# First group of a three-stage kernel: keys loaded with times in partitions and multiplied by a PSUM table, in place of PE transposes

## What was changed

The change does five things. The keys of the first four items are also loaded undecayed with times in partitions (`first_n`, 128 x 512 float32 each, 256 KB), and DVE multiplies each by a table in PSUM (`decay_first_k`); the four PE transposes of keys and their ACT copies go. The table is `pow_kr` of the keys, transposed by PE into bank 1 of `y_ps` ahead of the first scores; the transpose of `k_wide` moves there too, into bank 0, and its ACT copy ahead of `first_fill`. The two `keep_warm(2)` around the first scores and after `first_keys(2)` go. The third weight block is loaded ahead of items 4 and 5. In `W1_STEPS`, the blocks (OUT, 2) and (IN, 5) change places.

```diff
@@ -46,7 +46,7 @@
 IN, OUT = 0, 1
 
 W1_FIRST = [(IN, 0), (IN, 1), (OUT, 0), (IN, 2), (IN, 3)]
-W1_STEPS = {1: [(OUT, 1), (IN, 4)], 2: [(IN, 5)], 3: [(OUT, 2), (OUT, 3), (IN, 6)], 5: [(OUT, 4), (IN, 7), (OUT, 5)],
+W1_STEPS = {1: [(OUT, 1), (IN, 4)], 2: [(OUT, 2)], 3: [(IN, 5), (OUT, 3), (IN, 6)], 5: [(OUT, 4), (IN, 7), (OUT, 5)],
             7: [(OUT, 6), (OUT, 7)]}
 W1_ORDER = W1_FIRST + [x for _v in sorted(W1_STEPS) for x in W1_STEPS[_v]]
 
...
@@ -232,7 +229,8 @@
                                                      sem("w2_done"))
         product_done, own_ps, own_done = sem("product_done"), sem("own_ps"), sem("own_done")
         first_diag, odd_diag = sem("first_diag"), sem("odd_diag")
-        first_k_ps, first_k_done, first_out_ps = sem("first_k_ps"), sem("first_k_done"), sem("first_out_ps")
+        k_table_ps, first_k_done, first_out_ps = sem("k_table_ps"), sem("first_k_done"), sem("first_out_ps")
+        k_in = [sem(f"k_in{i}") for i in range(PER)]
         early_T, late_T, rk_done, rku_done, k_done = (sem("early_T"), sem("late_T"), sem("rk_done"), sem("rku_done"),
                                                       sem("k_done"))
         diag_sum, diag_done, scores_ps, scores_done = sem("diag_sum"), sem("filled"), sem("scores_ps"), sem("scores_done")
@@ -313,6 +311,9 @@
 
             def load_first_v(n):
                 sp.dma_start(buf(n)[:, T_COLS + WIDE:E_COLS], first_v[n]).then_inc(n_in[n], 16)
+
+            def load_first_n(n):
+                sp.dma_start(first_k(n), first_n[n]).then_inc(k_in[n], 16)
 
             def load_T(n):
                 i, _ = loads_of(n)
@@ -355,9 +356,11 @@
             load_first_T(3)
             load_first_v(2)
             load_first_v(3)
+            for n in range(PER):
+                load_first_n(n)
+            load_weights(2)
             load_chunk(4)
             load_chunk(5)
-            load_weights(2)
             sp.wait_ge(first_out_ps, 3)
             sp.dma_start(u_all, u.partition_broadcast(128)).then_inc(u_in, 16)
             for j in range(3, len(W1_FIRST) + W_BUFS - 1):
@@ -680,7 +683,7 @@
                 else:
                     pe.wait_ge(own_done, n)
                 for a in range(PAIRS):
-                    m = nc.tensor.matmul(y_ps[:, 0, 2 * a:2 * a + 2], kr_product[n % 2][:, a * ITEM:(a + 1) * ITEM],
+                    m = nc.tensor.matmul(h_ps[:, 0, 2 * a:2 * a + 2], kr_product[n % 2][:, a * ITEM:(a + 1) * ITEM],
                                          u_side[:, a, :], start=True, stop=True, skip_group_check=True)
                 m.then_inc(own_ps, 1)
 
@@ -694,16 +697,6 @@
                         m = nc.tensor.matmul(work_banks(n)[:, hh, p * ITEM:(p + 1) * ITEM], kr_T(n)[heads_rows(hh), 0, p, :],
                                              kr_T(n)[heads_rows(hh), 1, p, :], start=True, stop=True, skip_group_check=True)
                 m.then_inc(scores_ps, 1)
-
-            def first_keys(n):
-
-                if n == PER - 1:
-                    pe.wait_ge(own_done, PER)
-                elif n >= 1:
-                    pe.wait_ge(first_k_done, n)
-                for p in range(PAIRS):
-                    m = nc.tensor.transpose(first_k_ps_bank(n)[:, p * ITEM:(p + 1) * ITEM], kr_T(n)[:, 0, p, :], ident)
-                m.then_inc(first_k_ps, 1)
 
             def first_main(n):
 
@@ -827,7 +820,7 @@
                 if V < UNITS or ALL <= V < ALL + UNITS:
                     w_ready(pe, layer, IN, unit)
                 if V == 0:
-                    pe.wait_ge(first_k_done, PER - 1)
+                    pe.wait_ge(own_done, PER)
                 elif V == 1:
                     pe.wait_ge(first_k_done, PER)
                     pe.wait_ge(k_pow_done, 1)
@@ -886,29 +879,28 @@
             first_own(0)
             keep_warm(3)
             first_own(1)
-            keep_warm(2)
+
+            pe.wait_ge(table_done, 1)
+            for p in range(PAIRS):
+                m = nc.tensor.transpose(y_ps[:, 1, p * ITEM:(p + 1) * ITEM], pow_kr[:, 0, p, :], ident)
+            m.then_inc(k_table_ps, 1)
+            pe.wait_ge(k_wide_done, 1)
+            for p in range(PAIRS):
+                m = nc.tensor.transpose(y_ps[:, 0, p * ITEM:(p + 1) * ITEM], k_wide[:, p, :], ident)
+            m.then_inc(k_pow_ps, 1)
             first_item_scores(0)
-            first_keys(0)
             first_item_scores(1)
             first_main(0)
             first_own(2)
             first_main(1)
-            first_keys(1)
             first_states(0)
             first_own(3)
             first_states(1)
             first_item_scores(2)
-            first_keys(2)
-            keep_warm(2)
             first_item_scores(3)
-            pe.wait_ge(k_wide_done, 1)
-            for p in range(PAIRS):
-                m = nc.tensor.transpose(y_ps[:, 1, p * ITEM:(p + 1) * ITEM], k_wide[:, p, :], ident)
-            m.then_inc(k_pow_ps, 1)
             first_main(2)
             first_main(3)
             first_product(0, half=0)
-            first_keys(3)
             first_states(2)
             first_product(0, half=1)
             first_states(3)
@@ -936,7 +928,7 @@
                 act.wait_ge(own_ps, n + 1)
                 if n == 3:
                     act.wait_ge(odd_diag, 1)
-                act.activation(own[:, n % 2, :], y_ps[:, 0, 0:H], ACT.Copy).then_inc(own_done, 1)
+                act.activation(own[:, n % 2, :], h_ps[:, 0, 0:H], ACT.Copy).then_inc(own_done, 1)
 
             def first_fill(n, hh):
 
@@ -947,10 +939,6 @@
                     m = act.activation(first_scores[n % 2][:, hh, p, :], ident, ACT.Copy,
                                        scale=own[:, n % 2, 2 * p + hh:2 * p + hh + 1])
                 m.then_inc(first_diag, 1)
-
-            def first_keys(n):
-                act.wait_ge(first_k_ps, n + 1)
-                act.activation(first_k(n), first_k_ps_bank(n), ACT.Copy).then_inc(first_k_done, 1)
 
             def first_x_hi(n):
                 act.wait_ge(first_out_ps, n + 1)
@@ -1016,28 +1004,24 @@
                     act.dma_start(out[:, :, g * GROUP:(g + 1) * GROUP], y_sb).then_inc(out_stored, 16)
 
             first_own(0)
+            act.wait_ge(pow_done, 1)
+            act.activation(k_wide.rearrange("p a (b t) -> p a b t", t=C),
+                           pow_chunk[:, 0].unsqueeze(2).to_broadcast([128, PAIRS, 2, C]), ACT.Copy).then_inc(k_wide_done, 1)
             first_fill(0, 0)
             first_fill(0, 1)
             first_own(1)
             weight_hi(0)
-            first_keys(0)
-            act.wait_ge(pow_done, 1)
-            act.activation(k_wide.rearrange("p a (b t) -> p a b t", t=C),
-                           pow_chunk[:, 0].unsqueeze(2).to_broadcast([128, PAIRS, 2, C]), ACT.Copy).then_inc(k_wide_done, 1)
             first_x_hi(0)
             first_own(2)
             first_fill(2, 0)
             first_x_hi(1)
-            first_keys(1)
             first_fill(2, 1)
             first_own(3)
-            first_keys(2)
             weight_hi(1)
             first_x_hi(2)
             first_x_hi(3)
-            first_keys(3)
             act.wait_ge(k_pow_ps, 1)
-            act.activation(k_pow, y_ps[:, 1, :].rearrange("p (h d) -> p h d", d=PAD)[:, :, 0:D], ACT.Copy)\
+            act.activation(k_pow, y_ps[:, 0, :].rearrange("p (h d) -> p h d", d=PAD)[:, :, 0:D], ACT.Copy)\
                .then_inc(k_pow_done, 1)
             for j in range(2, len(W1_FIRST) - 1):
                 weight_hi(j)
@@ -1135,12 +1119,17 @@
                 else:
                     last = chain(op)
             dve.wait_ge(power_step, last)
-            chain(dve.tensor_tensor(first_decay, state_decay[:, :], top, ALU.mult))
+            dve.tensor_tensor(first_decay, state_decay[:, :], top, ALU.mult).then_inc(table_done, 1)
 
             def decay_first(n):
                 t = buf(n)[:, 0:T_COLS]
                 dve.wait_ge(product_done, n + 1)
                 dve.tensor_tensor(t, t, pow_kr[:, :, :, :].rearrange("p i a t -> p (i a t)"), ALU.mult).then_inc(early_T, 1)
+
+            def decay_first_k(n):
+                dve.wait_ge(k_in[n], 16)
+                dve.wait_ge(k_table_ps, 1)
+                dve.tensor_tensor(first_k(n), y_ps[:, 1, :], first_k(n), ALU.mult).then_inc(first_k_done, 1)
 
             def mask_first(n):
                 if n % 2:
@@ -1245,16 +1234,20 @@
             mask_first(0)
             mask_first(1)
             decay_first(2)
+            decay_first_k(0)
             first_x_lo(0)
+            decay_first_k(1)
             first_x_lo(1)
-            dve.wait_ge(power_step, steps[0])
+            dve.wait_ge(table_done, 1)
             dve.wait_ge(state_zeroed, 1)
             first_state_of(0)
             decay_first(3)
             first_state_of(1)
+            decay_first_k(2)
             mask_first(2)
             mask_first(3)
             first_x_lo(2)
+            decay_first_k(3)
             first_x_lo(3)
             weight_lo(1)
```

(9 more changed lines are left out.)

## What the kernel has to compute

```python
# attention: batch 4, heads 8, S 768, D 48
for t in range(S):
    kt, vt, rt = (k[:, :, t], v[:, :, t], r[:, :, t])
    cur = np.einsum('bhd,bhe->bhde', u[None] * kt, vt)
    y[:, :, t] = np.einsum('bhd,bhde->bhe', rt, state + cur)
    state = w[None, :, :, None] * state + np.einsum('bhd,bhe->bhde', kt, vt)
# x = y as (3072, 384)
h = x @ w_in                              # 384 -> 2048
g = h * np.tanh(log1p(exp(h)))
x = g @ w_out                             # 2048 -> 384
h = x @ w_in2
g = np.where(h > 0.0, h, np.exp(np.minimum(h, 0.0)) - 1.0)
out = g @ w_out2
```

## Where the time went without the edit

| what | value |
|---|---|
| time, median of 3 | 866.85 us (866.63 to 867.14) |
| profiled execution: its own time / its span | 866.2 us / 864.7 us |
| granted TensorE clock, mean | 1.0 |
| busy: PE / PE weight loads / DVE / ACT / POOL | 858.7 / 710.9 / 508.0 / 379.9 / 177.6 us |
| chain that ended last | PE 95%, DVE 2%, ACT 1%, DMA 1% |

### One profiled run, no edit

One profiled execution on the slowest core, in us unless ns is written; L12 is line 12 of the kernel. 1 busy time (PEld: TensorE's weight loads), 2 busy tenths in 40 slices (PEclk: granted clock), 3 DMA queues, 4 the chain that ended last, 5 costly groups with the idle time before them and its releaser, 6 DMA issues.

```text
span 864.7 us, 14238 instructions
## 1 busy us (share of the span) xinstructions
PE 858.7 (99%) x6269; PEld 710.9 (82%) x6269; DVE 508.0 (59%) x518; ACT 379.9 (44%) x398; POOL 177.6 (21%) x116
## 2 busy tenths in 40 slices
PE   9999999999999999999999999999999999999998
PEld 7878888888888888888888888888888888888886
DVE  6798777765677775554359554554554554454443
ACT  5687765556666656666797221121121120220211
POOL 3762334433233342200236300000000000000000
PEclk9999999999999999999999999999999999999999
DMA  5654332222123212202223110000110000100100
GB/s 222 199 162 131 131 120 84 63 72 80 53 67 139 61 63 89 64 2 83 75 90 111 72 36 1 37 37 0 37 37 1 36 1 1 37 0 1 38 1 37
DMA packets 19058, 55.57 MB, mean 64 GB/s; under 512 B 2865, under 2 KB 4913, under 8 KB 18993
## 3 DMA queue, kind: packets, MB, share of 16 engines
q1 hardware_dynamic: 13968, 43.69, 15.0%
q10 hardware_dynamic: 5024, 10.95, 3.5%
HBM read 43.23 MB, written 9.44 MB: 61 GB/s over the span
## 4 chain that ended last, share of the span: by engine, by line
PE 95%; DVE 2%; ACT 1%; DMA 1%; issue 0%; DVEq 0%
PE y_ps L869 44%; PE h_ps L812 33%; PE a_ps L812 11%; PE a_ps L663 2%; PE a_ps L640 1%; PE a_ps L653 1%; DVE mid L1220 1%; PE y_ps L670 1%; DMA w_raw<-in_w_in 1%; DVE g_hi L1211 0%; DMA mid<-in_w 0%; ACT L991 0%; PE a_ps L694 0%; PE y_ps L694 0%; ACT mid L991 0%
## 5 line engine op out<-in xcount | busy, mean ns | idle before, releaser
L812 PE MATMUL h_ps<-x_split,win_hi 128*128 128x512 f32 (+1 forms) x864 | 265.8, 389 | 0.2 <-issue 0.2
L869 PE MATMUL y_ps<-g_hi,wout_hi 128*128 128x512 f32 x576 | 224.2, 389 | 0.8 <-DVE wout_lo L1204 0.8
L869 PE MATMUL y_ps<-g_lo,wout_hi 128*128 128x512 f32 x576 | 224.1, 389 | 0.0
L869 PE MATMUL y_ps<-g_hi,wout_lo 128*128 128x512 f32 x576 | 224.1, 389 | 0.0
L812 PEld LDWEIGHTS h_ps<-x_split,win_hi 128*128 128x128 f32 x864 | 159.7, 188 | 33.6 <-issue 0.7
L812 PE MATMUL h_ps<-x_split,win_lo 128*128 128x512 f32 (+1 forms) x432 | 166.8, 386 | 0.0
L1213 DVE TENSOR_TENSOR g_lo<-mid,g_hi 128x1024 fp32r<-128x1024 f32 x96 | 152.2, 1586 | 3.3
L1220 DVE TENSOR_TENSOR mid<-mid 128x1024 f32<-128x1024 f32 x48 | 60.9, 1269 | 133.2 <-ACT mid L991 133.1
L869 PEld LDWEIGHTS y_ps<-g_hi,wout_hi 128*128 128x128 f32 x576 | 108.1, 188 | 23.6 <-issue 1.2
L869 PEld LDWEIGHTS y_ps<-g_lo,wout_hi 128*128 128x128 f32 x576 | 108.1, 188 | 22.4
L869 PEld LDWEIGHTS y_ps<-g_hi,wout_lo 128*128 128x128 f32 x576 | 108.1, 188 | 22.4
(11 more groups left out here) (140 smaller groups left out, 824.5 us busy)
## 6 DMA issues: line engine op xcount, KB each, us to landing
att<-in_att SPq DMA_DIRECT2D x20, 584.0 KB, 5.8
att<-in_att SPq DMA_DIRECT2D x20, 512.0 KB, 3.7
w_raw<-in_w_in SPq DMA_DIRECT2D x16, 384.0 KB, 3.4
w_raw<-in_w_out SPq DMA_DIRECT2D x16, 384.0 KB, 3.1
x_dram<-mid ACTq DMA_DIRECT2D x6, 768.0 KB, 3.3
att<-x_dram SPq DMA_DIRECT2D x6, 768.0 KB, 4.3
out<-mid ACTq DMA_DIRECT2D x5, 768.0 KB, 3.8
mid<-in_first_T SPq DMA_DIRECT2D x2, 512.0 KB, 4.4
```

What stands on the lines that cost most here:

```text
L812: m = nc.tensor.matmul(ps, a, b_, start=n == 0, stop=n == len(terms) - 1)
L869: m = nc.tensor.matmul(y_ps[:, o, :], a, b_, start=unit == 0 and t == 0 and j == 0, stop=unit == UNITS - 1 and t == 1 and j == 2, skip_gro ...
```

## Expected

PE was taken to bound the kernel where the change acts; 2.1 us from PE's first group plus 0.8 us from the removed wait made 2.9 us, less 0.2 us, giving 864.1 us, range 862.9 to 865.9 us.

## On the chip

Run time stayed within half a per cent, down by 0.33%.

| | before | after |
|---|---|---|
| median | 866.85 us (865.79 to 868.0, 7 runs) | 864.1 us (863.38 to 864.56, 7 runs) |
| profiled execution: own time / span | 866.2 / 864.7 us | 864.19 / 862.7 us |
| busy PE / DVE / ACT / POOL | 858.7 / 508.0 / 379.9 / 177.6 us | 856.3 / 505.5 / 377.6 / 180.3 us |
| chain that ended last | PE 95%, DVE 2%, ACT 1%, DMA 1% | PE 99%, DVE 1% |

The ratio after to before is 0.9967, with a 95% interval of 0.9956 to 0.9979: faster by 0.33%, or 2.75 us by the medians.

The account below looks back on a forecast made before the run.

Parts of the forecast that it names:

- PE bounds the kernel there: From 7 us on PE runs nearly without a gap; the chain of waits goes through its scores, transposes and products.
- Four key transposes: Taken off PE in the first group: three at 0.59 us and the last at 0.44 us, about 2.2 us gained.
- one idle pair: The second pair of idle matmuls on PE goes, a gain of 0.46 us.
- Only 0.2 us for new small waits: Taken off the summed gain for new small waits at the masks and for the added 1 MB of loads.
- the table term: One added table transpose on PE, booked as a cost of 0.59 us.
- The tables ahead of the scores: Both tables push the first scores back some 0.3 us; little is lost, as DVE's mask of item 0 sets the pace.
- the idle pair that the tables replace: The first pair of idle matmuls, ahead of the first scores, only filled a wait of PE.
- DVE's four multiplies of the keys: Four multiplies of 128x512 on DVE, 0.68 us each, 2.7 us in all; most of this fits into gaps.
- The exchange of weight blocks: DVE makes the low part of (OUT, 2) at 54.48 us, so PE's 0.81 us wait at 64.07 us goes, worth 0.8 us.
- The rival: At 40 to 62 us ACT, DVE and weight loads don't move with PE, which waits there: 867.5 us; slower 0.05.

## Afterwards

### Why the prediction was right

The forecast was 864.1 us, from 2.1 us on PE in the first group, 0.8 us for a wait at 64 us, and 0.2 us taken off; 864.1 us was measured. The mechanism held, but that the figure was met this closely is luck: two terms of the group were off by more than 1 us each and cancelled. The main cause is that PE, which sets the end, has less between the scores of item 0 and the states of item 3 (22.41 us before, 20.30 us after, 2.11 us less), plus the exchange of two weight blocks, which ends a wait of 0.81 us. With the old order of the blocks the rest of the change alone brought the kernel to 865.26 us beside 867.02 us.

- PE bounds the kernel there: held, but for two waits. The chain that ended last is 99% PE after the change.
- Four key transposes are worth 2.2 us, one idle pair 0.5 us, one table costs 0.6 us, net 2.1 us: the total was right, the way to it was not. Behind the first scores, 3.26 us of PE's work went away: 2.21 us of key transposes, 0.46 us of idle matmuls and 0.59 us of the `k_wide` transpose, which moved forward. The scores, now back to back, saved 0.1 us twice. Against that stand two new waits of PE for DVE's masks, 0.70 and 0.69 us. That is 3.26 + 0.2 - 1.39 = 2.07 us less, beside 2.11 us measured. With three idle sets of transposes put back where the keys' had stood, 1.77 us of work, the group grew by only 0.69 us. The key transposes of item 0 were worth nothing: from the scores of item 0 to the first main product it was 2.78 us before and 2.76 us after, as PE there waits for DVE's mask in place of transposing, and with idle transposes put in it was 2.77 us.
- Only 0.2 us for new small waits: this step was mis-sized, the waits are 1.4 us. It was made up for by the table term. One table transpose was booked as a cost of 0.59 us, but the transpose of `k_wide` left the stretch, a gain of 0.59 us, and both tables ahead of the scores cost only 0.1 us there. That is 1.1 us better than booked, and the scores back to back gave 0.2 us more, against waits 1.2 us longer than booked.
- The tables ahead of the scores push them back by 0.3 us, and little of that is lost because the mask sets the pace: held in part. From the own product of item 0 to the first main product PE took 6.07 us before and 6.15 us after in the traces, about 0.1 us. But there was more to get: with `k_wide` transposed behind the scores instead, it took 5.73 us, and the kernel 862.99 us. And the idle pair that the tables replace did more than fill a wait: the kernel before without it took 867.58 us, with three of eleven executions at 871.46 to 872.35 us and a mean granted clock of 0.994.
- DVE's four multiplies of the keys, 2.7 us, fit into its gaps: right. Without them the kernel took 864.48 us, no faster, and the group 20.28 us against 20.30 us.
- The exchange of weight blocks ends the wait at 64 us: right, 0.8 us forecast. In the kernel before, this edit alone gave 865.96 us beside 867.02 us, ratio 0.9985 (0.9976 to 0.9994); taking it back from the changed kernel brought a wait of 0.7 us back. By these times it is worth 1.0 to 1.3 us, a little more than the wait.
- The rival, that ACT, DVE and the weight loads hold PE up between 40 and 62 us: did not happen. PE has no wait in that stretch after the change, and the added 1 MB of loads causes no wait of PE.

A single pair of traces would have shown less: PE's first product started at 6.87 us in the one before and at 7.95 us in the one after, with the same instructions ahead. That is 1.1 us of chance, half as large as the effect. Nor did such a head start carry to the end: profiled once more, the changed kernel ended the group 0.68 us earlier, and its span was 862.8 us beside 862.7 us.

### What to carry to other kernels

Work taken off the bounding engine is worth its length only up to the point where another engine's step in the same stretch is equally late; follow each piece to the next wait instead of adding up lengths. A wait of TensorE early in a kernel can cost several times its own length through the granted clock (here about 3 us for 0.94 us), so fill it with work that is needed anyway (here a table's transpose), and compare the spread of the executions as well as the median. When a change has two independent parts, cost them apart: between a third and a half of this gain came from the order of two weight blocks.

### What the runs showed of the hardware that was not expected

The changed kernel was also run with the scores of item 0 ahead of both table transposes. A wait of 0.94 us in front of these scores (PE busy 0.20 us between 9 and 10 us) was followed by a granted clock of 0.50, 1.2 GHz in place of 2.4 GHz, from about 11.5 to 18.3 us; sixteen matmuls that take 1.06 us took 2.08 us. With four idle matmuls in the wait the clock stayed at 1.00 and the executions lay between 863.83 and 865.19 us, where without them they lay between 863.27 and 868.07 us, and those at 867.08 us and above all had a mean granted clock of 0.995 or 0.996. Waits of 0.70 us later in the group, at 13 and 22 us, in front of the main products, were followed by no fall in either trace of the changed kernel. The length of the wait alone doesn't decide it: with the scores first and fewer idle matmuls at the start, the clock stood at 0.50 from 11 to 17 us after a wait of 0.31 us.

The idle matmuls at the very start take a different time in each execution. The same five took 1.42 us in the trace of the kernel before, 2.24 us in that of the changed kernel, and 1.41 us in a second trace of the changed kernel, though the granted clock is shown as 1.00 there in all. Timeline of PE, kernel before, then after, then after once more:

```profile
5.61 1.42 PE L628 MATMUL h_ps<-g_hi 128*128 128x512 f32 x5
```

```profile
5.87 2.24 PE L631 MATMUL h_ps<-g_hi 128*128 128x512 f32 x5
```

```profile
5.38 1.41 PE L631 MATMUL h_ps<-g_hi 128*128 128x512 f32 x5
```

Most of the nine ahead of them start 0.43 us apart, and 512 columns in 0.43 us is the lower of the two levels, 1.2 GHz; later ones start 0.23 us apart. By these distances the rise came at about 5 us in the kernel before and in the second trace of the changed kernel, and at about 7.5 us in the first. The Trainium skill, page "TensorE: Matmul & The Clock Gate", Part 1, says that the number of matmuls run slowly at the start differs between runs of one kernel; these traces agree, with 1.41 and 2.24 us for the same five matmuls of one kernel.

Taking idle matmuls away at the start never helped: with 1 in place of 5 ahead of the first product, the changed kernel took 867.01 us in place of 863.93 us. Its six executions of 866.93 to 868.88 us show a mean granted clock of 0.998 or 0.996, so the clock has a part in it. But one of 877.44 us shows 0.999, and its profiled execution, of 865.48 us, has a clock of 1.00 from 9 to 24 us and two waits of PE, 1.5 us in all, that the profile puts down to nothing. What else stretches these executions stays open.
